# A first batch in three short attention steps, with MLP blocks and slots laid out anew

**Profile.** How to read it: one execution, slowest core, us unless ns; L and a number is a source line. 1 busy time by engine, 2 the same in 40 slices (tenths; PEclk the granted TensorE clock), 3 DMA queues, 4 the chain that set the end, 5 groups by cost and what they waited for, 6 DMA issues and landing times.

```text
span 1023.4 us, 24525 instructions
## 1 busy us (share of the span) xinstructions
PE 987.6 (97%) x10904; PEld 850.8 (83%) x10904; DVE 459.5 (45%) x795; ACT 360.3 (35%) x658; POOL 119.1 (12%) x129
## 2 busy tenths in 40 slices
PE   5699899999999999999999999999999999999998
PEld 4598789988888888888999988888888888888886
DVE  6687777768586754333335322223222222222222
ACT  1454544362534334333435422212222222221222
POOL 2344330202020102000003420000000000000000
PEclk9889899999999999999999999999999999999999
DMA  5462223222131110000004200000000000000000
GB/s 195 145 202 94 72 61 97 79 64 86 54 85 49 34 42 14 1 1 1 1 1 138 94 1 1 31 1 1 31 1 0 32 0 1 31 1 1 31 1 31
DMA packets 17544, 46.16 MB, mean 45 GB/s; under 512 B 2337, under 2 KB 3361, under 8 KB 17441
## 3 DMA queue, kind: packets, MB, share of 16 engines
q1 hardware_dynamic: 17152, 44.21, 13.7%
q10 hardware_dynamic: 288, 0.40, 0.1%
HBM read 38.70 MB, written 4.72 MB: 42 GB/s over the span
## 4 chain that ended last, share of the span: by engine, by line
PE 88%; DVE 6%; issue 2%; ACT 2%; DMA 1%; POOL 1%; SPq 0%; ACTq 0%; DVEq 0%; POOLq 0%
PE h_ps L472 48%; PE acc_ps L488 32%; PE att_ps L392 5%; DVE rkwd L579 2%; PE att_ps L402 1%; DVE rkwd L562 1%; PE att_ps L377 1%; ACT rkwd L671 1%; DVE X L589 1%; POOL rkwd L346 1%; PE att_ps L442 1%; DVE A L548 1%; PE att_ps L426 1%; DMA rkwd<-rkw_in 0%; PE att_ps L414 0%
## 5 line engine op out<-in xcount | busy, mean ns | idle before, releaser
L472 PE MATMUL h_ps<-XH,W_rest 128*128 128x512 f32 x720 | 231.3, 389 | 0.0
L488 PE MATMUL acc_ps<-G,W 128*128 128x384 f32 (+1 forms) x1008 | 218.7, 361 | 0.0
L472 PE MATMUL h_ps<-XH,W 128*128 128x384 f32 (+1 forms) x672 | 213.9, 373 | 4.1 <-DVE X_lo L595 4.1
L611 DVE TENSOR_TENSOR G<-act,G 128x512 fp32r<-128x512 f32 (+1 forms) x184 | 129.3, 703 | 169.0 <-ACT G L755 168.9
L488 PEld LDWEIGHTS acc_ps<-G,W 128*128 128x128 f32 x1008 | 182.3, 189 | 17.2
L755 ACT ACTIVATE G<-act 128x512 fp32r<-128x512 f32 (+1 forms) x184 | 109.4, 594 | 193.2 <-PE acc_ps L488 92.0
L606 DVE TENSOR_TENSOR act<-act,h_ps 128x512 f32<-128x512 f32 x72 | 49.5, 688 | 282.1 <-ACT act L744 282.1
L472 PEld LDWEIGHTS h_ps<-XH,W_rest 128*128 128x128 f32 x720 | 135.1, 188 | 28.0
L472 PEld LDWEIGHTS h_ps<-XH,W 128*128 128x128 f32 x672 | 126.8, 191 | 18.2 <-issue 4.3
L744 ACT ACTIVATE act<-h_ps 128x512 f32<-128x512 f32 x72 | 43.1, 598 | 278.0 <-PE h_ps L472 278.0
L472 PE MATMUL h_ps<-X_lo,W_rest 128*128 128x512 f32 x360 | 140.0, 389 | 0.0
(11 more groups left out here) (51 smaller groups left out, 646.2 us busy)
## 6 DMA issues: line engine op xcount, KB each, us to landing
rkwd<-rkw_in SPq DMA_DIRECT2D x47, 384.0 KB, 3.1
rkwd<-v_in SPq DMA_DIRECT2D x16, 384.0 KB, 3.1
W_raw<-w_in SPq DMA_DIRECT2D x16, 384.0 KB, 4.5
W_rest_raw<-w_in SPq DMA_DIRECT2D x10, 576.0 KB, 3.8
out<-X SPq DMA_DIRECT2D x18, 256.0 KB, 2.2
X<-Y SPq DMA_DIRECT2D x16, 72.0 KB, 2.6
W_first_raw<-w_in SPq DMA_DIRECT2D x2, 576.0 KB, 4.4
rkwd<-rkw_in ACTq DMA_DIRECT2D x1, 384.0 KB, 4.9
```

The costliest lines, as they stand in the source:

```text
L472: last = nc.tensor.matmul(h_ps[i][:, 0:w], weights(second, f, wp, half * DM + k * P), X_lo[:, k, STARTS[t]:STARTS[t] + w] if xp else XH[:, ...
L488: last = nc.tensor.matmul(acc_ps[:, k, 0:w], weights(second, f, wp, at + k * P), G[buffer(n)][:, gp, 0:w], start=(f == 0 and p == 0), stop ...
L611: nc.vector.tensor_tensor(g[:, 1, 0:w], act_sb[buffer(n)][:, 0:w], g[:, 0, 0:w].bitcast(fp32), ALU.subtract).then_inc(s_glo, 1)
```

**Old kernel.**

| what | us |
|---|---|
| time, median of 3 | 1024.84 (1023.57 to 1025.66) |
| the profiled execution | 1025.27 |
| its span in the trace | 1023.4 |
| TensorE busy | 987.6 (97%) |
| VectorE busy | 459.5 (45%) |
| ScalarE busy | 360.3 (35%) |
| GpSimd busy | 119.1 (12%) |

**Computes.**

```python
# attention: B, H, S, D = 4, 8, 768, 48; for every batch and head, token by token
cur = einsum('bhd,bhe->bhde', u * k_t, v_t)
y_t = einsum('bhd,bhde->bhe', r_t, state + cur)
state = w_t[..., None] * state + einsum('bhd,bhe->bhde', k_t, v_t)
# first MLP: x is (3072, 384), w_in (384, 2048), w_out (2048, 384)
h = x @ w_in
x = (h * clip(h + 3, 0, 6) / 6) @ w_out
# second MLP: w_a, w_b (384, 1536), w_out (1536, 384)
out = ((x @ w_a) * (x @ w_b)) @ w_out
```

**Patch.** Batch 0 is cut into three steps of 256 tokens and the other batches stay in two of 384, so there are nine steps and 64 mixed tiles where there were 56. All loops over chunks go by the step's own size. Tile n moves two places on: tile 0 stands at place 2 of step 1, and two places with tiles alone follow the last step. The first MLP's blocks are 256, 512 (five times), 256 tokens. The first tile of a block waits for each part of X by itself and does the passes with X_lo last. The remainders of block 0 are made at place 1 of step 1. In a level only 64 - L keys are loaded as weights. The carried states have two buffers.

```diff
-SEG = S // 2
-NCS = SEG // C
-NSTEP = 2 * B
+STEPS = tuple((0, 256 * i, 256) for i in range(3)) + tuple((b, 384 * i, 384) for b in range(1, B) for i in range(2))
+NSTEP = len(STEPS)
+MAXSEG = 384
 NPLACE = 8
-SUMS = (2 * NCS, 2 * NCS - 2)
+AHEAD = 2
...
-BLOCKS1 = (384, 384, 512, 512, 512, 384, 384)
+BLOCKS1 = (256, 512, 512, 512, 512, 512, 256)
...
 NMIX = NPLACE * (NSTEP - 1)
+NMIXB = NMIX // NF1
+def seg(s):
+    return STEPS[s][2]
+def width(s):
+    return 2 * seg(s)
+def ncs(s):
+    return seg(s) // C
+def nt(s):
+    return width(s) // P
+def token(s):
+    return S * STEPS[s][0] + STEPS[s][1]
+def begins(s):
+    return STEPS[s][1] == 0
+def ends(s):
+    return STEPS[s][1] + seg(s) == S
+def sums(s):
+    return 2 * (ncs(s) - (1 if ends(s) else 0))
...
-            if t < 4:
-                return NF1 * t - 5
-            return NMIX + 2 if t == 4 else first_of(t - 1) + 6
+            if t <= 2:
+                return NF1 * t - 1
+            return NF1 * t - 5 if t <= NMIXB else max(first_of(t - 1) + 6, NMIX + 2)
 
         def lo_after(t):
-            return hi_after(t) + 1 if t < 4 else hi_after(t)
+            return hi_after(t) + 1 if 2 < t <= NMIXB else hi_after(t)
...
-                    n = NPLACE * (s - 1) + i
+                    n = NPLACE * (s - 1) + i - AHEAD
                     yield s, i, n if n >= 0 else None
+            for i in range(AHEAD):
+                yield NSTEP, i, NMIX - AHEAD + i
...
-                sp.dma_start(cols(slice(0, P), at, S), rkw_d[s, x, :, 0:S]).then_inc(s_rk[i], 16)
+                sp.dma_start(cols(slice(0, P), at, width(s)), rkw_d[s, x, :, 0:width(s)]).then_inc(s_rk[i], 16)
...
-                for c in range(NT):
+                for c in range(nt(s)):
                     for h in range(2):
                         for g in range(2):
...
-                            keys = HALF if slot == TOP else C
+                            keys = C - L
...
+                order = [(k, p) for k in range(KT) for p in range(len(PASSES))]
                 if f == 0:
-                    pe.wait_ge(s_xhi, KT * (t + 1))
-                    pe.wait_ge(s_xlo, KT * (t + 1))
+                    order.sort(key=lambda kp: (PASSES[kp[1]][1], kp))
...
+                    for k, p in order:
+                        wp, xp = PASSES[p]
+                        if f == 0 and half == 0:
+                            pe.wait_ge(s_xlo if xp else s_xhi, KT * t + k + 1)
...
-                if i == 0:
-                    take_first(s, 0)
-                    if s == 1:
-                        split_lo(0)
-                    raise_level(s, 0, FIRST)
-                    take_first(s, 1)
-                    raise_level(s, 1, FIRST)
+                if s == NSTEP:
+                    pass
+                elif i == 0:
+                    for x in range(2):
+                        take_first(s, x)
+                        raise_level(s, x, FIRST)
                 elif i < TOP - 1:
                     for x in range(2):
                         take_scores(s, x, i)
                         raise_level(s, x, i)
+                        if s == 1 and i == 1 and x == 0:
+                            split_lo(0)
```

More of the change, by code:

```diff
@@ L93, in build @@
                 A = [alloc(at, f"A{x}", [P, 2, NT, C]) for x in range(2)]
-                Y3 = alloc(at, "Y3", [P, SEG])
-                carry = [alloc(at, f"carry{x}", [P, 2, D]) for x in range(2)]
+                Y3 = alloc(at, "Y3", [P, MAXSEG])
+                carry = [alloc(at, f"carry{x}", [P, 2, 2, D]) for x in range(2)]
                 mask = alloc(at, "mask", [P, NL - 2, HALF], i32)
@@ L218, in sums_before @@
         def sums_before(s):
-            return sum(SUMS) * (s // 2) + SUMS[0] * (s % 2)
+            return sum(sums(i) for i in range(s))
         def places():
@@ L233, in y_out, with y_in @@
             if to is Y3:
-                return Y3[rows, :].rearrange("p (c g t) -> p g c t", g=2, t=C)[:, g]
-            out = X[rows, x:2 * x + 1, s * SEG:(s + 1) * SEG].rearrange("p a (c g t) -> p g a c t", g=2, t=C)[:, g]
+                return Y3[rows, 0:seg(s)].rearrange("p (c g t) -> p g c t", g=2, t=C)[:, g]
+            out = X[rows, x:2 * x + 1, token(s):token(s) + seg(s)].rearrange("p a (c g t) -> p g a c t", g=2, t=C)[:, g]
             return out if x else out[:, 0]
-        def y_in(x, rows, g, pairs):
-            n = NT // 2
+        def y_in(s, x, rows, g, pairs):
+            n = nt(s) // 2
             src = att_ps[x][rows, g, pairs[0] * n * C:(pairs[-1] + 1) * n * C]
@@ L263, in load_v @@
                 sp.wait_ge(s_t[x], s + 1)
-                sp.dma_start(cols(slice(0, P), at, S), v_d[s, x]).then_inc(s_v[i], 16)
+                sp.dma_start(cols(slice(0, P), at, width(s)), v_d[s, x, :, 0:width(s)]).then_inc(s_v[i], 16)
             def load_slice(n):
@@ L273, in pack @@
                 for half in range(2):
-                    dst = X[64 * half + 48:64 * half + 64, :, s * SEG:(s + 1) * SEG]
-                    sp.dma_start(dst, Y3[64 * half:64 * half + 48, :]).then_inc(s_pack, 16)
+                    dst = X[64 * half + 48:64 * half + 64, :, token(s):token(s) + seg(s)]
+                    sp.dma_start(dst, Y3[64 * half:64 * half + 48, 0:seg(s)]).then_inc(s_pack, 16)
             def place_begins(s, i):
@@ L338, in decays @@
                 for i, L in enumerate(LEVELS):
-                    n = S // (2 * L)
+                    n = width(s) // (2 * L)
                     if i == 0:
@@ L344, in decays @@
                         pool.wait_ge(s_step[x], (NL - 1) * s + i)
-                    dst = cols(slice(0, P), decay_at(x) + t_base(2 * L), n) if i < NL - 1 else cols(slice(0, P), decay_at(x) + CHUNK_AT, 2 * NCS)
+                    dst = cols(slice(0, P), decay_at(x) + t_base(2 * L), n) if i < NL - 1 else cols(slice(0, P), decay_at(x) + CHUNK_AT, 2 * ncs(s))
                     ins = nc.gpsimd.tensor_tensor(dst, AP(rkwd, at, [[WID, P], [2, n]]),
@@ L435, in chunks_in_front @@
                 pe.wait_ge(s_local, 2 * s + x + 1)
-                for m in (2, 1, 4, 3, 8, 5, 10, 7, 0, 9, 6, 11):
-                    a, n = divmod(m, NCS)
-                    if n == 0 and s % 2 == 0:
+                for m in (2, 1, 4, 3, 8, 5, 10, 7, 0, 9, 6, 11) if ncs(s) == 6 else (2, 1, 6, 3, 0, 5, 4, 7):
+                    a, n = divmod(m, ncs(s))
+                    if n == 0 and begins(s):
                         continue
                     for h in range(2):
-                        state = carry[x][head(h), a, :] if n == 0 else cols(head(h), r_at + S + m * D, D)
+                        state = carry[x][head(h), (s - 1) % 2, a, :] if n == 0 else cols(head(h), r_at + S + m * D, D)
                         last = nc.tensor.matmul(att_ps[x][head((h + m) % 2), m % 2, m // 2 * C:(m // 2 + 1) * C],
@@ L469, in hidden @@
                 for half, i in enumerate(hidden_banks(n)):
[L470 to L475, removed]
+                    for k, p in order:
+                        wp, xp = PASSES[p]
+                        if f == 0 and half == 0:
+                            pe.wait_ge(s_xlo if xp else s_xhi, KT * t + k + 1)
+                        last = nc.tensor.matmul(
+                            h_ps[i][:, 0:w], weights(second, f, wp, half * DM + k * P),
+                            X_lo[:, k, STARTS[t]:STARTS[t] + w] if xp else XH[:, t % 2, k, 0:w],
+                            start=((k, p) == order[0]), stop=((k, p) == order[-1]))
                 last.then_inc(s_h, 1)
@@ L535, in take_first @@
                 nc.vector.copy_predicated(
-                    AP(A[x], 0, [[2 * NT * C, P], [NT * C, 2], [C, NT], [1, C]]),
-                    AP(first_mask, 0, [[C, P], [0, 2], [0, NT], [1, C]]),
-                    AP(att_ps[x], 0, [[1024, P], [512, 2], [C, NT], [1, C]])).then_inc(s_taken[x], 1)
+                    AP(A[x], 0, [[2 * NT * C, P], [NT * C, 2], [C, nt(s)], [1, C]]),
+                    AP(first_mask, 0, [[C, P], [0, 2], [0, nt(s)], [1, C]]),
+                    AP(att_ps[x], 0, [[1024, P], [512, 2], [C, nt(s)], [1, C]])).then_inc(s_taken[x], 1)
             def take_scores(s, x, slot):
@@ L543, in take_scores @@
                 m, n = L // 2, C // L
-                out = AP(A[x], m, [[2 * NT * C, P], [NT * C, 2], [C, NT], [L, n], [1, m]])
-                mk = AP(mask, (slot - 1) * HALF, [[(NL - 2) * HALF, P], [0, 2], [0, NT], [m, n], [1, m]])
-                dt = AP(att_ps[x], 0, [[1024, P], [512, 2], [HALF, NT], [m, n], [1, m]])
+                out = AP(A[x], m, [[2 * NT * C, P], [NT * C, 2], [C, nt(s)], [L, n], [1, m]])
+                mk = AP(mask, (slot - 1) * HALF, [[(NL - 2) * HALF, P], [0, 2], [0, nt(s)], [m, n], [1, m]])
+                dt = AP(att_ps[x], 0, [[1024, P], [512, 2], [HALF, nt(s)], [m, n], [1, m]])
                 dve.wait_ge(s_mask, 16)
@@ L568, in sum_states @@
                 done = sums_before(s)
-                for n in range(1, NCS + 1 - s % 2):
```

(61 more changed lines are left out.)

4 lines of the change are left out of this document (2 added, 2 removed).

**After the run.** Slower: a run takes 0.54% more time than it did.

The kernel after takes 1029.99 us (median of 6, 1028.24 to 1032.81) against 1024.59 us for the kernel before (median of 6): a ratio of 1.0054 with a 95% interval of 1.0037 to 1.007, slower by 5.4 us where 12 us faster was forecast. The profiled execution took 1028.24 us, with a span of 1026.4 us against 1023.4 us, so the two traces differ by 3.0 us: the traced execution of the kernel after is the fastest of its six, that of the kernel before a little above its median, and what the traces give is kinder to the change than the medians by about 2.4 us.

The account below looks back on a forecast made before the run. TensorE was taken to bound the kernel nearly everywhere, with VectorE pacing the start. Start -10, attention left over +4, half-clock tiles -4, shorter keys -3, up to 2 back: about -12 us, so 1012 us, range 1005 to 1021.

Parts of the forecast that it names:

- Two narrow and two wider blocks cancel: First MLP's blocks: nine matmuls near 1.25 us at 256 columns, 1.73 at 384, 2.21 at 512, so no net change.
- the feared weight-load limit: 256-column matmuls, held by weight loads, cost nearly 0.17 us: some 30 us added, about 1040 us; chance of slower 0.09.
- The first step shrinks from 36 us to about 25: Start of attention: the first step, now two thirds as long, falls from 36 us to about 25.
- Two tile-free places of step 1, some 6 us: After the first step: some 6 us, so the first tile starts near 38 to 39 us, about 10 earlier.
- the 4 to 5 us of attention put off: Filled stretch: attention left for it grows by some 0.27 of a step, about 4 us of TensorE.
- The half-clock tiles should mostly go, 4 us: Tiles at 48 to 58 us, at half clock and some 4 us too long, should mostly go.
- Mixed places with 256-column tiles: even, perhaps 2 us worse: Places with attention and narrow tiles: TensorE waits somewhat for VectorE, not in 512-column blocks behind; even, perhaps 2 us worse.
- Shorter key loads, 0.5 us a step: Attention's four middle levels: fewer keys loaded save about 0.5 us a step, some 3 us in all.

**Why the prediction was wrong.**

The forecast was 12 us faster; the kernel is 5.4 us slower, 17.4 us off. The main cause of its being slower is the first MLP's last block of 256 tokens: with the last two blocks 384 and 384 instead of 512 and 256, and nothing else changed, the kernel takes 1024.37 us, even with the kernel before (0.9997, 0.9983 to 1.0011) and 5.6 us faster than the change. The other 12 us are the gain that was forecast, for the start most of all, and did not come. Where it went is read from the traces, and runs show it in part only.

- **"Two narrow and two wider blocks cancel": the step that failed.** It was right for TensorE alone: nine matmuls of 256 columns take 1.24 us, in line with 1.73 at 384 and 2.21 at 512, and the feared weight-load limit (about 0.17 us a matmul) isn't there. It left out what a tile must cover. While the last block runs, GpSimd makes the remainders of the second MLP's weights, 2.7 us an instruction. A VectorE subtraction that starts meanwhile (`gate_lo`, which makes the remainder of a tile's result, the input of TensorE's next matmuls) ends only with it: 1.7 to 2.0 us in place of 0.42. A tile of 384 columns (18 matmuls of 0.174 us, 3.1 us of TensorE) is longer than that instruction, one of 256 (18 of 0.120 us, 2.2 us) is shorter, and TensorE waited six times, 4.1 us, for the subtraction. With 384 columns the subtraction was held nearly as long (up to 1.73 us), and TensorE never waited for it. With those GpSimd instructions cut to 32 columns and the narrow block kept, the waits vanished and the kernel took 1025.98 us, 4.0 us less. The Trainium skill, in "SBUF — State Buffer", section "Who interferes with whom", says that a VectorE instruction with two inputs in SBUF contends with a GpSimd instruction that reads SBUF, and calls the contention an exclusive lock. The trace agrees: the subtraction that began at 555.26 us ended 0.29 us after GpSimd's instruction, while the multiplication with an operand in PSUM kept its 0.42 us.

- **"The first step shrinks from 36 us to about 25": the number came, 24.7 us, in part by luck.** The step took 33.7 us before, not 36; two thirds of that are 22.5 us. It shrank by less than its tokens did.

- **"Two tile-free places of step 1, some 6 us": mis-sized.** They took 12.75 us. TensorE was busy for 5.6 of it, which is about what was forecast; the prediction does not say what its 6 us were worked out from. The places went at the pace of VectorE (10.8 us busy). Its multiplications by decays (`raise_level`) averaged 1.40 us there, where most of them fell beside GpSimd's decays and weight remainders, and took 0.68 us beside an idle GpSimd; the remainders of block 0 (1.43 us) stood in the same queue. So the first tile came at 43.6 us and not 38 to 39, 4.7 us earlier than before, which by estimate just pays for the 4 to 5 us of attention put off. With the tiles one place on in place of two (and the last blocks 384 and 384) the first tile came at 37.35 us and the kernel took 1021.92 us, 2.4 us less than with two and 2.3 us less than the kernel before. With steps and blocks of before and the tiles still two places on, the first tile came 7.6 us later than before, and the kernel took 1025.86 us, no faster than before in spite of its shorter keys.

- **"The half-clock tiles should mostly go, 4 us": wrong.** TensorE was more than half idle in the two tile-free places, at a granted clock of 0.61, and the first tiles again ran at half clock: it was 0.50 from 34 to 50 us, where six matmuls of 256 columns took 1.65 us, while nine took 1.24 us later.

- **"Mixed places with 256-column tiles: even, perhaps 2 us worse": mis-sized for that stretch.** From the first tile to the end of batch 0, fourteen places that hold both attention and a narrow tile took 65.45 us, 4.7 us each, where TensorE's work at full clock is 2.2 us of tile and, for a level, 1.1 us of attention (64 matmuls of 17.4 ns). It idled for 10.0 us there, against 2.1 us over the eight places of the kernel before from its first tile to the end of batch 0. The subtraction `gate_lo` averaged 1.27 us there for an instruction of 0.42 us. What gives it back are the 512-column blocks behind, over batches 1 to 3, where TensorE idles 1.8 us against 8.1 us.

- **"Shorter key loads, 0.5 us a step": right by the rows.** At 200 to 330 us a level matmul takes 17.4, 16.0, 14.9 and 13.9 ns at 62, 60, 56 and 48 keys, against 17.0 ns at 64: 96 x (68.0 - 62.2 ns) = 0.56 us a step. What it saves of the kernel's time was not tried alone.

One explanation of the front fell. GpSimd's remainders of the first MLP's weights do cost about 10 us, but they cost the old kernel nearly the same: without them the new one gained 12.2 us (to 1017.75 us) and the old one 10.4 us (to 1013.91 us). So the front's missing gain is not that the change made this contention much worse. By the traces it lies in the tile-free places and in narrow tiles beside VectorE's chain; one tile-free place less gave 2.4 us, and how the rest divides was not settled.

**What to carry to other kernels.**

In this kernel a tile had to be long enough to cover not only its own chain over the other engines but a foreign instruction that held one of them: 3.1 us of tile covered GpSimd's 2.7 us, 2.2 us did not, and no width between was tried. So look up which engine works beside a narrow block, and how long its instructions are, before counting columns. A stretch without filler goes at the pace of the engine that sets it, so scale that engine's rows, with the contention of the stretch in them, not TensorE's. When an early stage is shortened, follow the work put off into the next one: here a first step shorter by 9 us left the front only about even.

**What was unexpected of the hardware.**

The clock column of a view can say 1.00 where TensorE ran at half rate. In the kernel without GpSimd's remainders of the first MLP's weights it says 1.00 all through the front, yet the first six matmuls of 256 columns, at 42.08 us, took 1.65 us, exactly what six took in the kernel after under a clock of 0.50. The first clock record of that trace comes at about 50 us, and nine matmuls took 1.24 us at 51.91 us. The first steps show the same: in the kernel after 64 level matmuls with 62 keys took 2.29 us at 8.94 us, under a clock of 1.00, and 1.17 us at 74.89 us. At the start of an execution the lengths of the rows tell the rate, and the column does not. The mean clock of an execution is no better guide to its time: the kernel after took 1028.24 to 1029.54 us at 0.99 to 0.998 and 1030.45 to 1032.81 us at 0.983, but with the last blocks 384 and 384 an execution at 0.995 took 1025.42 us and one at 0.989 took 1022.66 us.
